# State rows' inner units in three fp32r products, and a fourth expert tile turned by TensorE

**Trace summary.** One profiled execution on the slowest core, in us unless ns is written; L12 is line 12 of the kernel. 1 busy time (PEld: TensorE's weight loads), 2 busy tenths in 40 slices (PEclk: granted clock), 3 DMA queues, 4 the chain that ended last, 5 costly groups with the idle time before them and its releaser, 6 DMA issues.

```text
span 642.4 us, 12568 instructions
## 1 busy us (share of the span) xinstructions
PE 621.6 (97%) x4110; PEld 486.1 (76%) x4111; DVE 458.1 (71%) x713; ACT 391.5 (61%) x501; POOL 55.4 (9%) x81
## 2 busy tenths in 40 slices
PE   8899999999999999999999999889999999999996
PEld 7677667677776777776678888778888888888874
DVE  5999999988878799875779669464832662474381
ACT  2899779897678886796886472444522542263270
POOL 3100000000300003000003031010010010100101
PEclk9999999999999999999999999899999999999998
DMA  9904476100723002334001722681821371155150
GB/s 272 284 3 174 158 191 202 66 2 2 231 68 131 1 2 88 112 131 132 0 2 68 249 80 92 184 284 33 272 72 42 102 236 49 49 182 161 49 163 6
DMA packets 46631, 74.25 MB, mean 116 GB/s; under 512 B 9299, under 2 KB 19027, under 8 KB 46592
## 3 DMA queue, kind: packets, MB, share of 16 engines
q1 hardware_dynamic: 28000, 58.24, 28.0%
q10 hardware_dynamic: 15552, 6.35, 4.8%
q0 software_dynamic: 3040, 9.13, 3.7%
HBM read 62.44 MB, written 12.16 MB: 116 GB/s over the span
## 4 chain that ended last, share of the span: by engine, by line
PE 66%; DVE 20%; ACT 7%; issue 4%; DMA 2%; ACTq 1%; POOL 0%; DVEq 0%; POOLq 0%; SPq 0%
PE PS L814 16%; PE PS L843 16%; PE PS L703 15%; PE PS L648 7%; PE PS L823 2%; DVE qq L1618 2%; PE PS L684 2%; DVE qq L1601 2%; DVE ww L1606 2%; DVE gl L1624 2%; PE PS L724 2%; PE PS L600 1%; ACT ww L1114 1%; DVE WL L1462 1%; PE PS L616 1%
## 5 line engine op out<-in xcount | busy, mean ns | idle before, releaser
L703 PE MATMUL PS<-WH,gh 128*128 128x512 f32 x256 | 103.1, 403 | 2.9 <-DVE gl L1624 2.9
L703 PE MATMUL PS<-WH,gl 128*128 128x512 f32 x256 | 100.0, 391 | 0.0
L703 PE MATMUL PS<-WL,gh 128*128 128x512 f32 x256 | 99.7, 390 | 0.0
L1223 ACT ACTIVATE hsb<-PS 128x512 f32<-128x512 f32 x42 | 24.5, 598 | 67.4 <-PE PS L814 45.9
L703 PEld LDWEIGHTS PS<-WH,gh 128*128 128x128 f32 x256 | 48.1, 188 | 22.6 <-issue 7.6
L1700 DVE TENSOR_TENSOR WL<-raw,WH 128x1024 f32 (+1 forms) x48 | 57.0, 1218 | 10.0 <-ACT WH L1205 9.4
L843 PE MATMUL PS<-WH,hh 128*128 (+1 forms) x160 | 62.8, 393 | 0.0
L843 PE MATMUL PS<-WH,hl 128*128 (+1 forms) x160 | 62.4, 390 | 0.0
L843 PE MATMUL PS<-WL,hh 128*128 (+1 forms) x160 | 62.3, 389 | 0.0
L1205 ACT ACTIVATE WH<-raw 128x1024 f32 (+1 forms) x48 | 49.1, 1055 | 21.4 <-DMA raw<-in_w 20.8
L1231 ACT ACTIVATE hh<-PS 128x512 fp32r<-128x512 f32 x40 | 21.9, 596 | 64.5 <-PE PS L823 48.7
(11 more groups left out here) (284 smaller groups left out, 1205.4 us busy)
## 6 DMA issues: line engine op xcount, KB each, us to landing
raw<-in_w SPq DMA_DIRECT2D x48, 512.0 KB, 5.4
raw<-in_w_in SPq DMA_DIRECT2D x36, 512.0 KB, 4.8
zy<-by_expert ACTq DMA_DIRECT2D x76, 64.0 KB, 1.9
raw<-in_w_out SPq DMA_DIRECT2D x8, 512.0 KB, 6.5
by_expert<-junk SPq DMA_DIRECT2D x1, 2080.0 KB, 9.8
wr<-in_w_in SPq DMA_DIRECT2D x4, 512.0 KB, 10.0
X<-in_x SPq DMA_DIRECT2D x3, 512.0 KB, 5.7
x_0a<-in_x SPq DMA_DIRECT2D x8, 128.0 KB, 4.3
```

The costliest lines, as they stand in the source:

```text
L703: mm = pe.matmul(PS[:, 2 + t, :], a[:, v % 2, e, t * P:t * P + P], w[:, 8 + p, e * 512:e * 512 + 512], start=(p == 0 and e == 0 and i == 0 ...
L1223: a.activation(hsb[:, j * 512:j * 512 + 512], PS[:, j, :], ACT.Relu).then_inc(hs_rdy, 1)
```

**Starting point.**

| what | value |
|---|---|
| time, median of three runs | 643.9 us |
| the profiled execution's own time; its span | 644.33 us; 642.4 us |
| TensorE busy (matmuls) | 621.6 us, 97% |
| VectorE busy | 458.1 us, 71% |
| ScalarE busy | 391.5 us, 61% |
| the four squares of the state's neighbour unit (line 1150, ScalarE) | one stretch, 291.60 to 294.57 us |
| TensorE busy, ScalarE busy, VectorE busy in 310 to 320 us | 10.00, 9.18, 7.58 us |
| TensorE busy, granted clock in 410 to 420 us | 7.96 us, 0.83 |

**Task.**

```python
def _attn_ref(x, state):                       # x (4, 8, 512, 64), state (4, 8, 32, 64)
    a = softmax(scale * x @ state.T);   xread = a @ state
    a2 = softmax(scale * state @ x.T);  sread = a2 @ x
    return concatenate([xread, sread], axis=2)
def _moe_ref(x, w_in, w_out):                  # x (2176, 512): 4 * (512 + 32) rows; inner width 2048
    h = x @ w_in
    sp = np.where(h > 20.0, h, np.log1p(np.exp(np.minimum(h, 20.0))))
    return (h * np.tanh(sp)) @ w_out
def _moe2_ref(x, expert_emb, tau, w1, w2):     # 8 experts, 512 -> 1024 -> 512
    expert_idx, gate_w = argmax and its softmax weight of cosine(x, expert_emb) / tau
    for e in range(E):
        mask = expert_idx == e
        h = np.maximum(x[mask] @ w1[e], 0.0)
        out[mask] = gate_w[mask, None] * (h @ w2[e])
```

**Modification.** The inner products of the two state units take fp32r halves: `sh` is split once (`sh_high`, `sh_low`), and each of the eight streamed weight blocks of `z0` and `z1` is split by ScalarE (`z_high`) and VectorE (`z_low`), four at unit `z0`'s predecessor and four at `z0` itself; the blocks' raw slots come free at `z_low`. The fourth sequence's squares move one unit later. In the tail the fourth tile is loaded as rows (`y3`), turned by TensorE between the halves of the third tile's `PA`, and copied to `yt` by VectorE; two blocks of the second tile's `PB` move behind that `PA`; the next expert's third block's load waits for `y3`; two of its blocks are split by ScalarE before the second ReLU, and one by VectorE before `y_lo`. The table of tile starts is written earlier.

```diff
             def HB(p):
-                pe.wait_ge(sh_e, sh_upto(B - 1))
                 pe.wait_ge(m_lo, NB * B)
+                if p == 0:
+                    pe.wait_ge(shl_rdy, 1)
...
-                        r = RING["z", 2 * p + e, g]
-                        pe.wait_ge(in_w[r % NSTAGE], 16 * (r // NSTAGE + 1))
+                        i = 4 * p + 2 * e + g
+                        pe.wait_ge(z_lo, i + 1)
                         for j in range(2):
-                            mm = pe.matmul(PS[:, 6 + e, :], sh[:, 2 * g + j, :], raw_v[:, r % NSTAGE, j, :],
-                                           start=(g == 0 and j == 0), stop=(g == 1 and j == 1))
+                            for n, (a, w) in enumerate(((shh, ZH), (shh, ZL), (shl, ZH))):
+                                mm = pe.matmul(PS[:, 6 + e, :], a[:, 2 * g + j, :], w[i % 4][:, j, :],
+                                               start=(g == 0 and j == 0 and n == 0), stop=(g == 1 and j == 1 and n == 2))
                     mm.then_inc(hz_mm, 1)
...
-            PB(t1, (4, 5))
-            pe.wait_ge(tab_rdy, 3)
+            pe.wait_ge(tab_rdy, 4)
             less4 = pe.value_load(...)
-            PA((0, 2))
-            PB(t1, (6, 7))
+            PA((0, 2), (0,))
+            TY((0, 3))
+            PA((0, 2), (1,))
+            PB(t1, (4, 5, 6, 7))
...
+            def z_high(i):                                    # ScalarE
+                r = RING["z", i // 2, i % 2]
+                if i == 0:
+                    act.wait_ge(sr_mm, B)
+                if i >= 4:
+                    act.wait_ge(hz_mm, i // 2 - 1)
+                act.wait_ge(in_w[r % NSTAGE], 16 * (r // NSTAGE + 1))
+                a.activation(ZH[i % 4][:], raw_v[:, r % NSTAGE], ACT.Copy).then_inc(z_hi, 1)
...
+                if c == 3 and n == 2:
+                    M_hi(3, 3)
+                if u in (Z0 - 1, Z0):
+                    z_high(4 * (u - Z0 + 1))
+                    z_high(4 * (u - Z0 + 1) + 1)
                 if SEQ[u - 1][0] == "m":
                     mish_hi(u - 1)
+                if u in (Z0 - 1, Z0):
+                    z_high(4 * (u - Z0 + 1) + 2)
+                    z_high(4 * (u - Z0 + 1) + 3)
...
-                    if n == 2:
-                        squares(done, (0, 1) if c < 3 else range(ST))
-                    if n == 3 and c < 3:
-                        squares(done, (2, 3))
+                    if n == 2 and c < 3:
+                        squares(done, (0, 1))
+                    if n == 3:
+                        squares(done, (2, 3) if c < 3 else range(ST))
...
             start = start_of((0, 3))
+            act.dma_start(y3, scratch[bass.ds(start, P), 0:DM]).then_inc(in_y3, 16)
+            load_gate((0, 3), start)
...
-            load_turned((0, 3), start)
...
                 relu(t, 0)
+                if flag:
+                    for b in (0, 1):
+                        whi(base, b, slot)
                 relu(t, 1)
                 y_hi(after(t))
                 if flag:
-                    for b in range(KT):
+                    for b in range(2, KT):
                         whi(base, b, slot)
...
+            def z_low(i):                                     # VectorE, placed as z_high is
+                ...
+                dve.wait_ge(z_hi, i + 1)
+                v.tensor_tensor(ZL[i % 4][:], raw_v[:, r % NSTAGE], ZH[i % 4][:].bitcast(F32), ALU.subtract).then_inc(z_lo, 1)
...
-            y_turn((0, 3))
+            dve.wait_ge(ty_t, 4)
+            v.tensor_copy(yt[:], PS[:, y_bank((0, 3)), :].rearrange("p (k m) -> p k m", k=KT)).then_inc(zy_t, 1)
...
+                if flag:
+                    wlo(base, 0, slot)
                 y_lo(after(t))
                 if flag:
-                    for b in range(KT):
+                    for b in range(1, KT):
                         wlo(base, b, slot)
```

More of the change, by code:

```diff
@@ L234, in build @@
         sh = sb_at("sh", [P, KT, P], F32, sh_at)
+        ZH = ([sb_at(f"zh{i}", [P, 2, 512], F32R, wh_at + k * SLOT) for i, k in enumerate((6, 7, 3))]
+              + [sb_at("zh3", [P, 2, 512], F32R, x3_at)])
+        ZL = [sb_at(f"zl{i}", [P, 2, 512], F32R, wl_at + k * SLOT) for i, k in enumerate((6, 7, 3, 4))]
+        shh = sb_at("shh", [P, KT, P], F32R, x3_at + SLOT)
+        shl = sb_at("shl", [P, KT, P], F32R, x3_at + SLOT + 4 * DM)
         wr = [[sb_at(f"wr{k}{g}", [P, 2, 512], F32, wl_at + (12 + 2 * k + g) * SLOT) for g in range(HG)] for k in range(2)]
@@ L256, in build @@
         gt = put("gt", [P, 2])
+        y3 = zy.rearrange("p t c -> p (t c)")
         def heads(j):
@@ L327, in build @@
         hz_mm = sem("hz_mm")
+        shh_rdy, shl_rdy, z_hi, z_lo = sem("shh_rdy"), sem("shl_rdy"), sem("z_hi"), sem("z_lo")
         w_hi, w_lo = sem("w_hi"), sem("w_lo")
@@ L344, in build @@
         tb_v, tab_rdy = sem("tb_v"), sem("tab_rdy")
-        in_yg, in_zy, in_gt, zy_t = sem("in_yg"), sem("in_zy"), sem("in_gt"), sem("zy_t")
+        in_yg, in_y3, in_zy, in_gt, zy_t = sem("in_yg"), sem("in_y3"), sem("in_zy"), sem("in_gt"), sem("zy_t")
         ty_t, yh_rdy, yl_rdy, gid_rdy = (sem(n) for n in ("ty_t", "yh_rdy", "yl_rdy", "gid_rdy"))
@@ L381, in stream @@
                 if r >= NSTAGE:
-                    kind, k, *_ = STREAM[r - NSTAGE]
+                    kind, k, *g = STREAM[r - NSTAGE]
                     if kind == "o" and k >= OF:
                         sp.wait_ge(o_lo, k + 1 - OF)
+                    elif kind == "z":
+                        sp.wait_ge(z_lo, HG * k + g[0] + 1)
                     else:
-                        sp.wait_ge({"w": m_mm, "o": o_first, "z": hz_mm}[kind], k + 1)
+                        sp.wait_ge({"w": m_mm, "o": o_first}[kind], k + 1)
                 kind, k, *g = STREAM[r]
@@ L428, in expert @@
                     if isinstance(first_block, int) and b < NSTAGE:
-                        sp.wait_ge(hz_mm, 2 + b // 2 + 1)
+                        sp.wait_ge(z_lo, 4 + b + 1)
                     else:
                         sp.wait_ge(w_lo, first_block + (b + 1 - NSTAGE))
+                        if b == 2:
+                            sp.wait_ge(in_y3, 16)
                     if b < KT:
@@ L788, in TY @@
             def TY(t):
-                pe.wait_ge(in_yg, at(t, 16, 16))
+                if fourth(t):
+                    pe.wait_ge(in_y3, 16)
+                else:
+                    pe.wait_ge(in_yg, at(t, 16, 16))
                 if first(t):
@@ L793, in TY @@
                     pe.wait_ge(idx_rdy, RU[3] + 1)
+                y = y3 if fourth(t) else yg
                 for k in range(KT):
-                    mm = pe.transpose(PS[:, y_bank(t), k * P:k * P + P], yg[:, k:DM:KT], ident[:])
+                    mm = pe.transpose(PS[:, y_bank(t), k * P:k * P + P], y[:, k:DM:KT], ident[:])
                 mm.then_inc(ty_t, 1)
@@ L1018, in M_hi, with sh_high @@
                 a.activation(WH[:, k % NM].rearrange("p (g n) -> p g n", g=HG), PS[:, bank:bank + 2, :], ACT.Copy).then_inc(m_hi, 1)
+            def z_high(i):
[6 more added lines that the diff above has]
+                a.activation(ZH[i % 4][:], raw_v[:, r % NSTAGE], ACT.Copy).then_inc(z_hi, 1)
+            def sh_high():
+                act.wait_ge(sr_mm, B)
+                act.wait_ge(sh_e, sh_upto(B - 1))
+                a.activation(shh[:], sh[:], ACT.Copy).then_inc(shh_rdy, 1)
             def o_split(k):
@@ L1192, in start_of, with load_gate @@
                 return act.value_load(tab[0:1, bass.ds(at(t, 1, T_START), 1)], min_val=0, max_val=E * REG - P)
+            def load_gate(t, start):
+                act.dma_start(gt[:], scratch[bass.ds(start, P), GATE:GATE + 2]).then_inc(in_gt, 16)
             def load_turned(t, start):
-                if not fourth(t):
-                    act.wait_ge(zy_t, at(t, 1, -3))
-                    act.wait_ge(gid_rdy, at(t))
+                act.wait_ge(zy_t, at(t, 1, -3))
+                act.wait_ge(gid_rdy, at(t))
                 for q in range(4):
@@ L1200, in load_turned @@
                                   scratch[bass.ds(start, P), q * P:q * P + P].rearrange("(t i) c -> i t c", i=32)).then_inc(in_zy, 16)
-                act.dma_start(gt[:], scratch[bass.ds(start, P), GATE:GATE + 2]).then_inc(in_gt, 16)
+                load_gate(t, start)
             def whi(base, b, slot):
@@ L1308, in _ @@
                         turned(done, 2)
-                if kind == "m" and (n == 0 and c == 1 or n == 2 and c > 1):
+                if kind == "m" and (n == 0 and c == 1 or n == 2 and c == 2):
                     M_hi(c, n + 1)
@@ L1343, in _ @@
                 mish_c(u)
+                if c == 3 and n == 1:
+                    sh_high()
                 if c == 1 and n == 0:
@@ L1400, in _ @@
             start = start_of((0, 3))
+            act.dma_start(y3, scratch[bass.ds(start, P), 0:DM]).then_inc(in_y3, 16)
+            load_gate((0, 3), start)
```

(39 more changed lines are left out.)

**Outcome.** Change in run time: +0.38%.

The changed kernel takes 645.72 us, the median of 8 runs (645.11 to 648.27), against 643.8 us before: a ratio of 1.0038 with a 95% interval of [1.0025, 1.0051]. It is slower by 1.9 us by the medians, by 2.4 us by that ratio, and by 1.6 us of span in the two profiled executions.

The account below looks back on a forecast made before the run. TensorE was taken to bound the kernel in both places; a state part 5 us slower, saving included, and a tail giving back some 5 us summed to no change, 644.0 us, with a range of 639.5 to 649.0 us.

Parts of the forecast that it names:

- a loss of 5 us: State rows: the new copies and subtractions make this part 5 us slower, TensorE's saving included.
- a gain of 5 us: Tail: an earlier load, the TensorE turn and two blocks split sooner give back some 5 us.
- The saving on TensorE: State products: 24 fp32r products in place of eight plain fp32 save 1.0 us each, 2.0 us for both.
- the first four copies: State rows, ScalarE: these copies fit, since ScalarE waited there and the four squares (3.0 us) leave that unit.
- the second state unit's tanh: State rows, ScalarE: comes some 5.5 us later, after taking off 0.72 us of waiting and 1 us for an earlier product.
- ScalarE's last four copies: State rows: the other four copies push the next tanh back by 4 us.
- The squares' share: State rows: the squares, now behind the following unit, push the second state unit's tanh 3 us more.
- most of the delay reaches TensorE: Unit behind the state units: VectorE ended at 320.56, TensorE's product began at 320.73 us; no slack, so most delay passes on.
- the way to the slow side: Beside the state products: new waits of 2 to 4 us also drop TensorE's clock, for 649 us; slower 0.26.
- the 2.04 us wait for the fourth tile: Tail: TensorE waited this long, then first products ran at half rate, about 1.7 us lost; part of the 5 us.
- The wait for a ReLU: Tail: TensorE waited 1.00 us for a ReLU queued behind weight blocks, 0.8 us just after; part of the 5 us.
- the second tail term that failed: Tail: the prediction gives no separate size for moving two blocks; it puts the whole tail at some 5 us back.

**Why the prediction was right.**

The main cause of the measured outcome: in the profiled execution the state rows' part makes TensorE 4.7 us late, because eight copies on ScalarE and eight subtractions on VectorE, with four squares moved behind them, delay the work that TensorE waits for; the tail gives back 3 to 4 us of it (with the tail's part alone the kernel took 640.77 us against 643.89 us, 3.1 us less by the medians and 3.7 us, with an interval of 2.4 to 5.1, by the ratio). The forecast was no change, 644.0 us, from a loss of 5 us and a gain of 5 us; measured were 645.72 us and a ratio of 1.0038. The loss came about much as forecast, 4.7 us for 5, though one of its two queues was overlooked; the gain was put too high. What is left between them, 1.9 us, is small beside either, so that the sum came this near is partly luck. With the state rows' part alone the kernel took 651.07 us, 7.2 us more than before, which is further from the 5 us; see the end of this section.

- The saving on TensorE, 24 fp32r products in place of eight plain ones, was put at 2.0 us for both state units. TensorE was done with the second one at 309.12 instead of 311.23 us, 2.1 us sooner, but the products made only 1.6 us of it (5.76 and 5.60 us in place of 6.47 us each). Another 0.45 us was not foreseen: the ordinary product that follows lost 0.4 us at its start behind plain fp32 and does not behind fp32r. A plain fp32 product cost 0.81 us (6.47 us for eight) and an fp32r product 0.227 us, 3.6 times less. The Trainium skill (FP8 and Floating Point Precision, "TensorE Precision Notes") says that true fp32 takes four passes through the array; the trace shows somewhat less than four times.
- That the first four copies fit was right: the first state unit's tanh came at 295.79 us, 0.96 us sooner than before. That the second state unit's tanh would come about 5.5 us later (4 us of copies and 3 us of squares, less 1.7 us; its terms give 5.3) was nearly right: 316.71 against 311.83 us, 4.9 us.
- The reason given for it was half of the reason. The prediction laid the 4 us to ScalarE's last four copies. With those copies cut to 16 of 1,024 values the kernel did not get faster (ratio 1.0058), and TensorE's long wait, 3.95 us in the changed kernel, stayed at 3.91 us. With VectorE's last four subtractions cut instead, it stayed at 3.93 us. Only with both cut did that wait fall, to 2.28 us, and 3.35 us came back ahead of the tail. The two queues stand side by side in front of one VectorE operation of the first state unit, which comes behind VectorE's subtractions and needs an exponential that comes behind ScalarE's copies; it began at 304.80 us in the changed kernel, at 304.76 us with the copies cut, at 305.01 us with the subtractions cut, and at 302.26 us with both.
- The squares' share was right in size, 3 us: with them cut to almost nothing, TensorE's product at the end of the stretch began 2.96 us sooner, and the kernel took 643.4 us, a ratio of 0.9998. Their new place was no mistake by itself; put back in the old one, the kernel took 646.92 us, the same within the intervals, and the long wait, 3.76 us, stood one product earlier.
- That most of the delay reaches TensorE was right: the product that had no slack began at 325.46 instead of 320.73 us, 4.73 us late, against 5 us forecast. From the first state unit's tanh to that product it took 29.67 us instead of 23.98, 5.69 us longer, and the tanh came 0.96 us sooner. VectorE's operation that the product needs ended at 325.41 us, so it is the chain through ScalarE and VectorE that sets the time; of TensorE's saving only those 0.96 us counted, the rest went into its waits of 1.40 and 3.95 us.
- The fall of TensorE's clock had been named as the way to the slow side, on top of the 5 us. It happened, twelve products took 4.44 us instead of 2.82, but it added nothing there, which is worked out from rows: at full clock TensorE would have been through with them at 323.84 us and waited for VectorE until 325.41. With the squares put back the lower clock fell on other products, and the product began at 325.43 us all the same.
- The tail's 5 us was put too high; the tail alone gave 3.1 us by the medians, though the interval of 2.4 to 5.1 us does not quite exclude 5. The two largest parts came as forecast: the 2.04 us wait for the fourth tile went, and its products, at full clock, took 5.55 us instead of 7.19. Two terms failed. The wait for a ReLU was to go and did not: 1.38 us after the change, 0.70 us with the tail alone, 1.00 us before, with 0.83 or 0.84 us behind it in all three. From the trace, not from a run: ScalarE takes the next expert's last four weight blocks ahead of that ReLU and waited 2.92 and 0.58 us for their loads, and these loads start as VectorE's subtractions free the raw slots. The first of those subtractions began only at 414.91 us, after 2.85 us in which VectorE waited for nothing that the profile shows.

```profile
414.91 1.23 DVE L1762 TENSOR_TENSOR WL<-raw,WH 128x1024 f32 x1 [2.85 <-issue]
...
424.50 2.24 ACT L1239 ACTIVATE WH<-raw 128x1024 f32 x2 [2.92 <-DMA raw<-in_w]
...
427.32 1.06 ACT L1239 ACTIVATE WH<-raw 128x1024 f32 x1 [0.58 <-DMA raw<-in_w]
```

- The second tail term that failed: moving two blocks of a second product away left a new wait of 0.8 us ahead of the third tile, whose low half was not ready. Against that stood a gain of 1.3 us that was not foreseen, a wait for a weight block near the end (618.43 us) that is gone.

The 651.07 us of the state rows' part alone are more than the 648.6 us that the shifts of TensorE's rows allow, with 4 us between the runs. The two parts timed apart so add up to some 4 us, and the whole change measured 1.9; this is open.

**What to carry to other kernels.**

Trading TensorE passes for split operands moves work to the engines that make the splits; where those are nearly full and TensorE waits for them a few microseconds later, the 2 us saved on TensorE here ended as a loss of 4.7 us. Before a delay is laid to one engine's queue, look whether another has a queue just as long in front of the same operation: cutting one alone then shows nothing, and only cutting both tells. Two changes that are joined should be timed apart: here the tail by itself is 0.5 to 0.6% faster and was hidden behind the other.

**What was not expected of the hardware.**

A wait of 3.95 us, with TensorE busy before, was followed by products at 0.43 us apart for about 3 us; the records show the granted clock at 0.83 over that 10 us stretch, and the two spacings are those of the lower and the upper level, 1.2 and 2.4 GHz. The Trainium skill (TensorE: Matmul & The Clock Gate, "What's actually happening") names these two states, and the trace agrees: 0.43 and 0.227 us for the same product. Not every wait did this: in the kernel with the squares nearly taken out, three waits of 1.39, 1.17 and 1.41 us within 13 us left the granted clock at 1.00. Waits of 2.04 us (the kernel before), 2.23 us (the state rows' part alone) and 2.28 us (copies and subtractions both cut) were followed by the lower level too, with 0.83, 0.87 and 0.90 granted in a stretch of 10 us.
